# Attention in front of two expert layers: both heads of a pair in one matmul, v fetched once and the odd chunks' rows copied on chip

## The chip, the cores and the metric

One core of a Trainium2 chip runs the whole program. The metric is the device time in microseconds of one execution; lower is better. Engines are named as in the profile: TensorE (PE for matmuls, PEld for weight loads), VectorE (DVE), ScalarE (ACT), GpSimd (POOL) and SyncE (SP), which issues most DMAs.

## The reference, cut to what matters

The program is an attention over windows, followed by two expert layers. The change touches the attention alone:

```python
B, H, S, D = 4, 8, 768, 64
chunk, left_ctx, right_ctx, n_mem = 32, 16, 8, 8
scale = 1.0 / np.sqrt(D)
for c in range(S // chunk):                       # 24 chunks
    l_start = max(0, c * chunk - left_ctx)
    r_end = min(S, (c + 1) * chunk + right_ctx)
    k_full = concatenate([mem_k, k[:, :, l_start:r_end]], axis=2)   # 8 + up to 56 keys
    v_full = concatenate([mem_v, v[:, :, l_start:r_end]], axis=2)
    scores = scale * matmul(q_c, k_full.T)
    a = exp(scores - max(scores)); a = a / (sum(a) + 1e-9)
    out[:, :, c * chunk:(c + 1) * chunk] = matmul(a, v_full)
```

The attention output, 3072 tokens of 512 features (x1), goes through a soft mixture of 8 experts (weights w1a, w2a) and then a layer in which each token goes to two of 8 experts (w1b, w2b). All inputs and outputs are float32.

## The kernel before

**Pairs.** The 32 (batch, head) combinations are worked in 16 pairs of heads, four to a batch (`m` in the code is the pair in the batch, `g` its number). Head 0 of a pair has partitions 0 to 63, head 1 has 64 to 127. Batches 1 and 2 are in a hardware loop (`Fori`), 0 and 3 are written out.

**One pair, stage by stage.** SP loads q and k as 128-token tiles (L317) into a single buffer each. GpSimd reorders them so that both heads' features lie side by side (`reorder`, L468). TensorE turns the six q tiles and six k tiles (`turn_qk`, L572) into two PSUM banks, 4 tiles and 2 tiles. ScalarE copies the turned q into `qT` (L886) and copies the turned k into `kW` (L894, L904), a layout with one block of 64 keys per chunk: 8 memory keys and 56 window keys. Windows overlap, so each k column is copied up to twice, in nine copies. `scores` (L587) does 24 chunks x 2 heads matmuls on 64 rows x 32 columns of the array, 64 moving columns each, and after each second chunk `keep_clock` (L553) does a 128x128 f16 matmul whose result nobody reads. DVE masks the two edge windows (L1064, L1065), takes the maxima (L1067) and subtracts them (L1070). ScalarE takes the exponential (L912); DVE sums, adds epsilon and inverts (L1074 to L1077). TensorE turns the exponentials (`turn_a`, L601), ScalarE copies them to `aT` (L920), and `attend` (L616) multiplies with v, again 48 matmuls on 64x32 and 12 clock keepers. DVE's `norm` (L1083) multiplies with the inverse sums into `x1`.

**v.** DVE fills a v buffer with the memory rows of v, zeros elsewhere (`spread_memv`, L1099). SP then loads the windows (L338), chunk by chunk with their overlap: 56 rows for each of 24 chunks, in six DMAs a pair. There are two such buffers (`vW`).

**Order.** Each engine has its own queue in the order written out in the `step` functions. In step p, TensorE does scores of pair p+1, q turns of p+2, the turns of the exponentials of p, k turns of p+2, attend of p. ScalarE does the q copies of p+2, the a copies of p, the exponential of p+1, the k copies of p+2. DVE does the softmax of p+1, the norm of p and the memory spread of p+2. SP does q and k of p+2, v of p, memory v of p+1 and half a slot (1 MB) of expert weights (L357) in the first 12 pairs. GpSimd does only the reorders and, behind them, the zero fill of the output (L501) and of a table (L504), once the last scores are done (L498).

**Behind attention.** SP loads 36 MB of weights (L387) as slots come free; TensorE projects x1 (L655 to L675), makes the slot inputs (L701) and runs the first expert layer (L732, L761).

## Time and profile before

| | |
|---|---|
| Median of 3 runs | 758.82 us (754.58 to 764.75) |
| Profiled execution, its own time | 762.52 us |
| Its span | 760.8 us |
| Mean granted TensorE clock | 0.915 |
| Busy share of the span | PE 84%, DVE 44%, ACT 30%, POOL 24% |
| DMA | 117.5 MB, mean 154 GB/s |

The profile page gives the span in 40 slices of 19 us each: attention is the first 13. "PEclk" is the granted TensorE clock in tenths of full speed (2.4 GHz). Times are microseconds from the start of the span. A matmul in float32 shows as two records, a turn as one. The granted clock of the first 34 us has no record in the trace and is given as 1.00.

### The profile page before, as it was taken

The numbers are of one execution on the slowest core, as the hardware profiler recorded it, in microseconds if no ns is written. First come the engines' busy times: TensorE is split into PE (matmuls) and PEld (weight loads), VectorE is DVE, ScalarE is ACT, GpSimd is POOL, SyncE is SP. The second block draws the span as 40 slices with busy tenths as digits, with TensorE's granted clock in tenths as the row PEclk, the third lists the DMA queues.
The fourth block names the chain that finished last, engine by engine and source line by source line (L and its number), as shares of the span: only waits on it lengthen the run. The fifth ranks groups of instructions, "written<-read, shape, count | busy, mean of one in ns | idle before, by whom it ended". The sixth has DMA issues, their size and how long they took to land.

```text
span 760.8 us, 18972 instructions
## 1 busy us (share of the span) xinstructions
PE 642.0 (84%) x6916; PEld 357.9 (47%) x6917; DVE 332.4 (44%) x543; ACT 228.0 (30%) x616; POOL 184.6 (24%) x159
## 2 busy tenths in 40 slices
PE   5999999699998969766430899999989999999992
PEld 3566666366665526433100445445444545444441
DVE  2333334133434652156370465665555566531120
ACT  2422424042422220010020344443434443443341
POOL 2211101010102000004786032332332233322221
PEclk9998999599999989897655799999999999999997
DMA  7769677558539999999805836455454543343332
GB/s 154 221 163 187 173 193 182 160 139 194 93 60 308 106 317 395 397 408 409 313 10 124 175 42 152 58 137 120 79 139 62 120 78 52 44 52 41 43 48 33
DMA packets 120601, 117.51 MB, mean 154 GB/s; under 512 B 57600, under 2 KB 87088, under 8 KB 120544
## 3 DMA queue, kind: packets, MB, share of 16 engines
q1 hardware_dynamic: 109104, 93.80, 42.1%
q0 software_dynamic: 11440, 22.87, 19.8%
q8 instruction: 45, 0.74, 0.4%
q14 instruction: 12, 0.10, 0.1%
HBM read 91.79 MB, written 22.76 MB: 151 GB/s over the span
## 4 chain that ended last, share of the span: by engine, by line
PE 57%; DMA 21%; issue 10%; DVE 3%; SPq 3%; ACT 3%; POOL 0%; ACTq 0%; DVEq 0%; POOLq 0%
PE ps L831 21%; DMA out_dram<-logits,arena 9%; DMA out_dram<-comb,arena 9%; PE ps L553 9%; PE ps L587 7%; PE ps L616 7%; DMA arena<-in_moe_w_dram 3%; PE ps L572 3%; PE ps L822 2%; PE ps L655 2%; PE ps L732 1%; SPq L418 1%; SPq L433 1%; ACT arena L920 1%; PE ps L761 1%
## 5 line engine op out<-in xcount | busy, mean ns | idle before, releaser
L831 PE MATMUL ps<-arena 128*128 x1320 | 300.2, 381 | 4.3 <-issue 3.5
L831 PEld LDWEIGHTS ps<-arena 128*128 128x128 f16 x1320 | 125.8, 98 | 143.6 <-issue 11.4
L1385 DVE SCALAR_TENSOR_TENSOR arena<-ps,arena 128x1024 f16<-128x1024 f32 x55 | 67.3, 1224 | 171.4 <-ACT arena L998 171.4
L998 ACT ACTIVATE arena<-ps 128x512 f16<-128x512 f32 x110 | 59.7, 594 | 130.3 <-PE ps L822 130.3
L553 PE MATMUL ps<-ident 128*128 128x128 f16 x384 | 90.9, 237 | 0.6 <-issue 0.5
L587 PE MATMUL ps<-arena 64*32 64x64 f32 x1536 | 72.1, 248 | 11.1 <-issue 11.1
L531 POOL DMA_INDIRECT out_dram<-logits,arena x28 | 47.9, 1710 | 123.6 <-DMA out_dram<-comb,arena 75.1
L531 POOL DMA_INDIRECT out_dram<-comb,arena x27 | 47.8, 1770 | 115.5 <-DMA out_dram<-logits,arena 90.7
L616 PE MATMUL ps<-arena 64*32 64x64 f32 x1536 | 65.5, 228 | 5.2 <-ACT arena L920 5.0
L468 POOL COPY arena<-arena 128x768 f32<-128x768 f32 x32 | 26.5, 828 | 173.8 <-PE ps L572 156.1
L522 POOL DMA_INDIRECT slot_table<-arena,zeros x48 | 51.5, 1072 | 29.8 <-DVE zeros L1283 15.5
L886 ACT COPY arena<-ps 128x512 f32<-128x512 f32 (+1 forms) x32 | 14.6, 515 | 143.8 <-PE ps L572 143.8
L553 PEld LDWEIGHTS ps<-ident 128*128 128x128 f16 x384 | 37.0, 96 | 39.6 <-issue 8.8
L587 PEld LDWEIGHTS ps<-arena 64*32 64x32 f32 x1536 | 34.3, 113 | 27.4 <-issue 12.3
L793 PE MATMUL ps<-arena,soT 128*32 128x256 f32 x256 | 28.5, 479 | 19.1 <-issue 12.4
L1320 DVE TENSOR_REDUCE stat<-arena 128x1 f32<-128x2048 f32 x16 | 36.3, 2276 | 16.9 <-issue 16.9
L616 PEld LDWEIGHTS ps<-arena 64*32 64x32 f32 x1536 | 32.2, 105 | 21.5 <-issue 8.6
L1083 DVE TENSOR_TENSOR arena<-ps,stat 128x768 f32<-128x768 f32 (+1 forms) x16 | 15.3, 957 | 53.4 <-PE ps L616 53.4
L822 PEld LDWEIGHTS ps<-small,arena 128*128 x440 | 30.2, 98 | 17.3 <-issue 4.5
L822 PE MATMUL ps<-small,arena 128*128 128x128 f16 x440 | 35.6, 221 | 2.9 <-ACT small L990 2.8
L572 PE MATMUL ps<-ident,arena 128*128 128x128 f32 x192 | 34.1, 325 | 4.3 <-POOL arena L468 3.6
L1350 DVE SCALAR_TENSOR_TENSOR arena<-arena,stat 128x2048 f16<-128x2048 f32 x16 | 37.4, 2343 | 0.0
(212 smaller groups left out, 577.9 us busy)
## 6 DMA issues: line engine op xcount, KB each, us to landing
arena<-in_moe_w_dram SPq DMA_DIRECT2D x26, 2048.0 KB, 18.7
arena<-in_moe_w_dram SPq DMA_DIRECT2D x12, 1024.0 KB, 5.8
arena<-in_v_dram SPq DMA_DIRECT2D x32, 308.0 KB
out_dram<-zeros POOLq DMA_DIRECT2D x2, 3200.0 KB, 18.7
arena<-in_q_dram SPq DMA_DIRECT2D x16, 384.0 KB, 4.5
arena<-in_k_dram SPq DMA_DIRECT2D x16, 384.0 KB, 5.0
arena<-arena SPq DMA_DIRECT2D x16, 128.0 KB
slot_table<-trow POOLq DMA_DIRECT2D x1, 935.0 KB, 38.1
```

The costliest lines, as they stand in the source:

```text
L522: pool.indirect_dma_start(out=table, out_offset=bass.IndirectOffsetOnAxis(ap=posi[:, kk, t:t + 1], axis=0), in_=crow[:, t, kk, :], in_offs ...
L531: pool.indirect_dma_start(out=out, out_offset=bass.IndirectOffsetOnAxis(ap=tab[:, i, ROW - 1:ROW].bitcast(I32), axis=0), in_=ysb[i % 2], i ...
L553: mm(ps[:, bank, 3 * P:4 * P], ident[:, :].bitcast(F16)[:, 0:P], ident[:, :].bitcast(F16)[:, 0:P], start=True, stop=True)
L572: last = nc.tensor.transpose(psT[x % 2][:, t * P:(t + 1) * P], src[:, (x % 2) * 4 + t, :], ident[:, :])
L587: last = mm(psS[j * Q:(j + 1) * Q, h, t, :], qT[i][lo:lo + 64, c * CHUNK:(c + 1) * CHUNK], kW[i][lo:lo + 64, c + 1, :], start=True, stop=True)
L616: last = mm(psO[j * Q:(j + 1) * Q, h, t, :], aT[lo:lo + 64, c * CHUNK:(c + 1) * CHUNK], vW[i][lo:lo + 64, c, :], start=True, stop=True)
L822: last = mm(psH[par][:, c // 4, (c % 4) * P:(c % 4 + 1) * P], Gs[:, bass.ds(expert, 1), c * P:(c + 1) * P].rearrange("p o n -> p (o n)"), ...
L831: last = mm(psY[par], hT[par][:, ph, c, :], W2[:, bass.ds(expert, 1), pw, c, :].rearrange("p o n -> p (o n)"), start=(c == 0 and ph == 0 a ...
L998: nc.scalar.activation(hT[par][:, 0, 4 * n:4 * n + 4, :].rearrange("p c n -> p (c n)"), psH[par][:, n, :], ACT.Relu).then_inc(relu_act, 1)
L1320: V.tensor_reduce(wmax[:, n:n + 1], raw2[k][:, n * HALF:(n + 1) * HALF], AX, ALU.max, apply_absolute_value=True).then_inc(w2_peak, 1)
L1350: last = V.scalar_tensor_tensor(out=lo, in0=raw2[k][:, n * HALF:(n + 1) * HALF], scalar=sclW, in1=hi, op0=ALU.mult, op1=ALU.subtract)
L1385: V.scalar_tensor_tensor(out=hT[i % 2][:, 1].rearrange("p c n -> p (c n)"), in0=psH[i % 2].rearrange("p a n -> p (a n)"), scalar=0.0, in1= ...
```

## The change

Both heads of a pair share a matmul. `kB` holds the turned k of head 0 in partitions 0 to 63 of one half and that of head 1 in partitions 64 to 127 of the other half, zeros elsewhere, so one matmul on 128 rows with two stretches of 56 columns gives both heads' scores; windows are read as overlapping slices of one padded row, so k is copied once, by head. The memory keys lie the same way in `mkB`, and six matmuls of 128 tokens give their scores. `vB` is laid out the same way for v: rows by head, 128 columns for the two heads' features, zeros in the other head's half. An even chunk's block (8 memory rows and the window's 56) is fetched from HBM; an odd chunk's block is copied on chip from halves of the two even blocks beside it, head 0 by DVE, head 1 by ScalarE (`move_v`). GpSimd writes the memory rows of v into all blocks afterwards (`spread_memv`), and attend waits for that. `keep_clock` is gone. `qT` and `kB` have one buffer instead of two. On ScalarE the k copies stand ahead of the next pair's exponential. GpSimd's spread of pair g stands behind the reorder of pair g+2. The norm is two operations, one for each PSUM bank.

```diff
-        vW = [at(3, i * 24 * D, 24 * D).rearrange("p (c d) -> p c d", d=D) for i in range(2)]
-        raw = [at(3, 3072 + i * HP, HP).rearrange("p (h t d) -> p h t d", h=2, t=ST) for i in range(2)]
-        qn, kn = [at(3, 4608 + i * HP, HP).rearrange("p (t c) -> p t c", t=ST) for i in range(2)]
-        qT = [at(3, 6144 + i * HP, HP) for i in range(2)]
         CH = S // CHUNK
-
-        kW = [at(11, i * (CH + 2) * KEYS, (CH + 2) * KEYS).rearrange("p (c k) -> p c k", k=KEYS)
-              for i in range(2)]
-        aT = at(11, 2 * (CH + 2) * KEYS, HP)
+        PADDED = LEFT + S + RIGHT
+
+
+        EV, VB = CH // 2, CH + 1
+        vB = [at(3, i * VB * P, VB * P).rearrange("p (c n) -> p c n", n=P) for i in range(2)]
+        raw = [at(3, 2 * VB * P + i * HP, HP).rearrange("p (h t d) -> p h t d", h=2, t=ST) for i in range(2)]
+        mkB = at(3, 2 * VB * P + 2 * HP, 2 * P).rearrange("p (h n) -> p h n", h=2)
+        kB = at(11, 0, 2 * PADDED).rearrange("p (h n) -> p h n", h=2)
+        qT = at(11, 2 * PADDED, HP)
+        aT = at(11, 2 * PADDED + HP, HP)
+        qn, kn = [x.rearrange("p (t c) -> p t c", t=ST)
+                  for x in (at(11, 2 * PADDED + 2 * HP, HP), small[:, 256:256 + HP])]
         Eb = [x[:, :, :].rearrange("p t s -> p (t s)") for x in (logits, comb)]
...
-        psS = ps[:, 2:4, 0:ST * KEYS].rearrange("p h (t k) -> p h t k", k=KEYS)
+        psS = ps[:, 2:4, 0:3 * P].rearrange("p n (t h k) -> p n t h k", t=3, h=2)
         psA = [ps[:, 4 + i, 0:3 * P] for i in range(2)]
-        psO = ps[:, 6:8, 0:ST * D].rearrange("p h (t d) -> p h t d", d=D)
+        psO = ps[:, 6:8, 0:3 * P].rearrange("p n (t h d) -> p n t h d", t=3, h=2)
...
                 g = b * PPB + m
                 i = m % 2
-                sp.wait_ge(memv_spread, g + 1)
+                if not (isinstance(b, int) and b == 0 and m < 2):
+                    sp.wait_ge(pv_done, g - 1)
                 for h in range(2):
                     lo = h * 64
+                    own = slice(lo, lo + D)
                     base = (g * 2 + h) * (S * D)
                     for dst, src in (
-                            (vW[i][lo + NM:lo + KEYS, 1:CH - 1, :],
-                             bass.AP(v_h.tensor, base + (CHUNK - LEFT) * D,
-                                     [[D, WIN], [CHUNK * D, CH - 2], [1, D]])),
-                            (vW[i][lo + NM + LEFT:lo + KEYS, 0, :],
-                             bass.AP(v_h.tensor, base, [[D, WIN - LEFT], [1, D]])),
-                            (vW[i][lo + NM:lo + KEYS - RIGHT, CH - 1, :],
-                             bass.AP(v_h.tensor, base + ((CH - 1) * CHUNK - LEFT) * D,
-                                     [[D, WIN - RIGHT], [1, D]]))):
+                            (vB[i][lo:lo + 64, EV + 1:VB - 1, own],
+                             bass.AP(v_h.tensor, base + (64 - NM - LEFT) * D,
+                                     [[D, 64], [64 * D, EV - 1], [1, D]])),
+                            (vB[i][lo + NM + LEFT:lo + 64, EV, own],
+                             bass.AP(v_h.tensor, base, [[D, 64 - NM - LEFT], [1, D]])),
+                            (vB[i][lo:lo + NM + LEFT, VB - 1, own],
+                             bass.AP(v_h.tensor, base + (S - NM - LEFT) * D, [[D, NM + LEFT], [1, D]]))):
                         sp.dma_start(dst, src).then_inc(v_loaded[i], 16)
             def load_memv(b, m):
                 g = b * PPB + m
                 i = m % 2
-                if isinstance(b, int) and b == 0 and m < 2:
-                    sp.wait_ge(mvn_zeroed, 2)
-                else:
+                if not (isinstance(b, int) and b == 0 and m < 2):
                     sp.wait_ge(memv_spread, g - 1)
                 for h in range(2):
                     sp.dma_start(mvn[i][h * 64:h * 64 + NM, :],
...
             load_qk(0, 1)
+            sp.wait_ge(vb_zeroed, 1)
             load_v(0, 0)
             load_v(0, 1)
...
+                    if n == 0 and not first:
+                        if not (isinstance(b, int) and b == 0 and m < 3):
+                            pool.wait_ge(memv_spread, g - 2)
                     if not first:
                         pool.wait_ge(qk_turned, g * 4 - 2 + 2 * n)
...
+            def spread_memv(b, m, after):
+
+                g, i = b * PPB + m, m % 2
+                if not (isinstance(b, int) and b == 0 and m == 0):
+                    pool.wait_ge(memv_spread, g)
+                pool.wait_ge(v_moved_dve, g + 1)
+                pool.wait_ge(v_moved_act, g + 1)
+                pool.wait_ge(memv_loaded[i], (b * (PPB // 2) + m // 2 + 1) * 32)
+                pool.wait_ge(k_ordered, after)
+                pool.sem_inc(pool_passed, 1)
+                nc.gpsimd.tensor_copy(vB[i][0:NM, 0:CH, 0:D],
+                                      mvn[i][0:NM, :].unsqueeze(1).to_broadcast([NM, CH, D])
+                                      ).then_inc(memv_half, 1)
+                pool.wait_ge(memv_half, g + 1)
+                pool.sem_inc(pool_passed, 1)
+                nc.gpsimd.tensor_copy(vB[i][64:64 + NM, 0:CH, D:2 * D],
+                                      mvn[i][64:64 + NM, :].unsqueeze(1).to_broadcast([NM, CH, D])
+                                      ).then_inc(memv_spread, 1)
...
             reorder(0, 2)
+            spread_memv(0, 0, 3)
+            pool.wait_ge(memv_spread, 1)
...
             reorder(0, 3)
+            spread_memv(0, 1, PPB)
...
             with pool.Fori(1, B) as b:
                 for m in range(PPB):
                     reorder(b, m)
+                    spread_memv(*((b, m - 2) if m >= 2 else (b - 1, m + PPB - 2)), b * PPB + m + 1)
+            spread_memv(B - 1, PPB - 2, PAIRS)
+            spread_memv(B - 1, PPB - 1, PAIRS)
             pool.wait_ge(scores_done, PAIRS)
...
-
-            def keep_clock(bank):
-
-
-                mm(ps[:, bank, 3 * P:4 * P], ident[:, :].bitcast(F16)[:, 0:P], ident[:, :].bitcast(F16)[:, 0:P],
-                   start=True, stop=True)
...
                 pe.sem_inc(pe_passed, 1)
+                for t in range(ST):
+                    mm(psS[:, t // 3, t % 3, :, 0:NM], qT[:, t * P:(t + 1) * P],
+                       mkB[:, :, bass.ds(g * NM, NM)], start=True, stop=True)
                 for c in range(CH):
                     t, j = c // CPT, c % CPT
-                    for h in range(2):
-                        lo = h * 64
-                        last = mm(psS[j * Q:(j + 1) * Q, h, t, :], qT[i][lo:lo + 64, c * CHUNK:(c + 1) * CHUNK],
-                                  kW[i][lo:lo + 64, c + 1, :], start=True, stop=True)
-                    if c % 2 == 0:
-                        keep_clock(2)
+                    last = mm(psS[j * Q:(j + 1) * Q, t // 3, t % 3, :, NM:KEYS],
+                              qT[:, c * CHUNK:(c + 1) * CHUNK], kB[:, :, c * CHUNK:c * CHUNK + WIN],
+                              start=True, stop=True)
                 last.then_inc(scores_done, 1)
...
                 pe.wait_ge(v_loaded[i], (b * (PPB // 2) + m // 2 + 1) * 96)
                 if not (isinstance(b, int) and b == 0 and m == 0):
                     pe.wait_ge(x1_ready, g)
+                pe.wait_ge(memv_spread, g + 1)
                 pe.wait_ge(a_copied, g * 2 + 2)
                 pe.sem_inc(pe_passed, 1)
                 for c in range(CH):
                     t, j = c // CPT, c % CPT
-                    for h in range(2):
-                        lo = h * 64
-                        last = mm(psO[j * Q:(j + 1) * Q, h, t, :],
-                                  aT[lo:lo + 64, c * CHUNK:(c + 1) * CHUNK],
-                                  vW[i][lo:lo + 64, c, :], start=True, stop=True)
-                    if c % 2 == 0:
-                        keep_clock(6)
+                    last = mm(psO[j * Q:(j + 1) * Q, t // 3, t % 3, :, :], aT[:, c * CHUNK:(c + 1) * CHUNK],
+                              vB[i][:, c // 2 + (1 - c % 2) * EV, :], start=True, stop=True)
                 last.then_inc(pv_done, 1)
...
+            act.wait_ge(kw_zeroed, 1)
             act.wait_ge(mkT_done, 1)
-            nc.scalar.copy(mkT[:, :], ps[:, 2, 0:P]).then_inc(mkT_ready, 1)
-            act.wait_ge(mkT_ready, 1)
+            for h in range(2):
+                own = slice(h * 64, h * 64 + 64)
+                nc.scalar.copy(mkB[own, h, :], ps[own, 2, 0:P]).then_inc(mkT_ready, 1)
...
                 g, i = b * PPB + m, m % 2
-                if not (isinstance(b, int) and b == 0 and m < 2):
-                    act.wait_ge(scores_done, g - 1)
+                if not (isinstance(b, int) and b == 0 and m < 1):
+                    act.wait_ge(scores_done, g)
                 for x in range(2):
                     act.wait_ge(qk_turned, g * 4 + (x + 1))
                     tiles = (4, 2)[x]
-                    nc.scalar.copy(qT[i][:, x * 4 * P:(x * 4 + tiles) * P]
...
             def copy_k(b, m):
-                g, i = b * PPB + m, m % 2
-                nc.scalar.copy(kW[i][:, 1:CH + 1, 0:NM],
-                               mkT[:, bass.ds(g * NM, NM)].unsqueeze(1).to_broadcast([P, CH, NM]))
+                g = b * PPB + m
+                if not (isinstance(b, int) and b == 0 and m < 1):
+                    act.wait_ge(scores_done, g)
                 for x in range(2):
                     act.wait_ge(qk_turned, g * 4 + (x + 3))
...
+                    first, tiles = x * 4 * P, (4, 2)[x]
+                    for h in range(2):
+                        own = slice(h * 64, h * 64 + 64)
+                        last = nc.scalar.copy(
+                            kB[own, h, LEFT + first:LEFT + first + tiles * P].rearrange(
+                                "c (u p s) -> c u s p", p=P, s=2),
+                            psT[x][own, 0:tiles * P].rearrange("c (u s p) -> c u s p", p=P, s=2))
                     last.then_inc(k_copied, 1)
...
+            def move_v(b, m):
+
+                i = m % 2
+                act.wait_ge(v_loaded[i], (b * (PPB // 2) + m // 2 + 1) * 96)
+                nc.scalar.copy(vB[i][64:96, 0:EV, D:2 * D], vB[i][96:128, EV:VB - 1, D:2 * D])
+                nc.scalar.copy(vB[i][96:128, 0:EV, D:2 * D], vB[i][64:96, EV + 1:VB, D:2 * D]
+                               ).then_inc(v_moved_act, 1)
+
             def step(b, m, last=False):
                 ahead = not (last and m >= PPB - 2)
                 after = (b, m + 2) if m + 2 < PPB else (b + 1, m + 2 - PPB)
                 if ahead:
                     copy_q(*after)
                 copy_a(b, m)
+                if ahead:
+                    copy_k(*after)
                 if not (last and m == PPB - 1):
                     exp(*((b, m + 1) if m + 1 < PPB else (b + 1, 0)))
-                if ahead:
-                    copy_k(*after)
-
-            act.wait_ge(kw_zeroed, 1)
+                if not (last and m == PPB - 1):
+                    move_v(*((b, m + 1) if m + 1 < PPB else (b + 1, 0)))
+
             copy_q(0, 0)
             copy_k(0, 0)
             copy_q(0, 1)
             copy_k(0, 1)
             exp(0, 0)
+            move_v(0, 0)
...
-                V.tensor_tensor(
-                    x1[:, bass.ds(b * ST, ST), m * P:(m + 1) * P].rearrange("p t (h d) -> p h t d", h=2),
-                    psO, ri[i].rearrange("p (t h) -> p h t", h=2).unsqueeze(3).to_broadcast([P, 2, ST, D]),
-                    ALU.mult).then_inc(x1_ready, 1)
+                for n in range(2):
+                    last = V.tensor_tensor(
+                        x1[:, bass.ds(b * ST + n * 3, 3), m * P:(m + 1) * P].rearrange(
+                            "p t (h d) -> p t h d", h=2), psO[:, n],
+                        ri[i][:, n * 6:n * 6 + 6].rearrange("p (t h) -> p t h", h=2).unsqueeze(3).to_broadcast(
+                            [P, 3, 2, D]), ALU.mult)
+                last.then_inc(x1_ready, 1)
+
+            def move_v(b, m):
+
+                i = m % 2
+                dve.wait_ge(v_loaded[i], (b * (PPB // 2) + m // 2 + 1) * 96)
+                V.tensor_copy(vB[i][0:32, 0:EV, 0:D], vB[i][32:64, EV:VB - 1, 0:D])
+                V.tensor_copy(vB[i][32:64, 0:EV, 0:D], vB[i][0:32, EV + 1:VB, 0:D]).then_inc(v_moved_dve, 1)
...
                 norm(b, m)
-                if not (last and m >= PPB - 2):
-                    spread_memv(*((b, m + 2) if m + 2 < PPB else (b + 1, m + 2 - PPB)))
-
-            def spread_memv(b, m):
-
-                g, i = b * PPB + m, m % 2
-                dve.wait_ge(memv_loaded[i], (b * (PPB // 2) + m // 2 + 1) * 32)
-                V.tensor_copy(vW[i], mvn[i].unsqueeze(1).to_broadcast([P, CH, D])).then_inc(memv_spread, 1)
-
-            for i in range(2):
-                V.memset(mvn[i], 0.0).then_inc(mvn_zeroed, 1)
-            V.memset(at(11, 0, 2 * (CH + 2) * KEYS), 0.0).then_inc(kw_zeroed, 1)
-            dve.wait_ge(mvn_zeroed, 2)
-            spread_memv(0, 0)
-            spread_memv(0, 1)
+                if not (last and m == PPB - 1):
+                    move_v(*((b, m + 1) if m + 1 < PPB else (b + 1, 0)))
+
+            V.memset(at(11, 0, 2 * PADDED), 0.0)
+            V.memset(mkB, 0.0).then_inc(kw_zeroed, 1)
+            V.memset(at(3, 0, 2 * VB * P), 0.0).then_inc(vb_zeroed, 1)
+            move_v(0, 0)
             softmax(0, 0)
```

## Rows read from the trace of the kernel before

**Rows 1.** The page, parts 2 and 4: granted clock by slice; chain by line.
```profile
PEclk9998999599999989897655799999999999999997
...
PE ps L831 21%; DMA out_dram<-logits,arena 9%; DMA out_dram<-comb,arena 9%; PE ps L553 9%; PE ps L587 7%; PE ps L616 7%; DMA arena<-in_moe_w_dram 3%; PE ps L572 3%; PE ps L822 2%; PE ps L655 2%; PE ps L732 1%; SPq L418 1%; SPq L433 1%; ACT arena L920 1%; PE ps L761 1%
```

**Rows 2.** Timeline, 202 to 210: start us, us, engine, line, operation, tiles, count [idle before].
```profile
202.27 0.88 PE L572 MATMUL ps<-ident,arena 128*128 128x128 f32 x6
...
203.81 0.86 ACT L920 COPY arena<-ps 128x384 f32<-128x384 f32 x2
204.66 0.84 ACT L912 ACTIVATE comb<-comb 128x768 f32<-128x768 f32 x1
...
204.93 0.30 PE L616 MATMUL ps<-arena 64*32 64x64 f32 x4 [0.29 <-ACT arena L920]
...
205.53 0.95 DVE L1074 TENSOR_REDUCE stat<-comb 128x12 f32<-128x768 f32 x1 [0.91 <-ACT comb L912]
...
205.65 1.76 ACT L904 COPY arena<-ps 128x256 f32<-128x256 f32 x9
...
206.72 0.23 DVE L1077 RECIPROCAL stat<-stat 128x12 f32<-128x12 f32 x1
...
209.81 0.25 PE L616 MATMUL ps<-arena 64*32 64x64 f32 x2
```

**Rows 3.** Chain of waits in attention: start us, us, engine and line.
```profile
12.92 0.43 PE ps L587 x4
...
22.14 1.54 PE ps L572 x6
...
40.85 0.04 PE ps L616 x2
...
197.40 0.04 PE ps L616 x2
...
241.54 0.97 DVE arena L1083
```

**Rows 4.** Chain of waits behind attention, same columns.
```profile
290.16 1.75 PE ps L761 x64
...
297.92 22.04 DMA arena<-in_moe_w_dram
```

**Rows 5.** Timeline of GpSimd, end of attention.
```profile
227.99 3.09 POOL L501 DMA_DIRECT2D out_dram<-zeros  x2 [22.36 <-PE ps L587]
```

**Rows 6.** Windows: stretch, length, busy of PE, PEld, DVE, ACT, POOL; clock; DMA share; GB/s.
```profile
230.00:241.60 11.60, 10.54 (x217) 6.52 (x209) 3.96 (x5) 1.70 (x3) 3.62 (x2) 1.00 0.99 326
```

**Rows 7.** Groups of TensorE by shape: busy us, mean ns | idle before.
```profile
L803 PE MATMUL ps<-small,tri 128*128 128x8 f32 x2 | 0.6, 356 | 6.5 <-DVE small L1252 6.5
```

**Rows 8.** Groups of ScalarE by shape.
```profile
L886 ACT COPY arena<-ps 128x512 f32<-128x512 f32 x16 | 10.1, 630 | 143.8 <-PE ps L572 143.8
...
L886 ACT COPY arena<-ps 128x256 f32<-128x256 f32 x16 | 6.4, 400 | 0.0
```

**Rows 9.** Groups of DVE by shape.
```profile
L1127 DVE COPY arena<-ps 128x384 f32<-128x384 f32 x8 | 4.5, 558 | 5.3 <-PE ps L675 5.2
...
L1103 DVE MEMSET arena<- 128x3328 f32 x1 | 2.8, 2832 | 0.6 <-issue 0.6
...
L1225 DVE COPY arena<-arena 128x768 f32<-128x768 f32 x1 | 0.6, 560 | 0.0
```

**Rows 10.** Groups of GpSimd by shape.
```profile
L468 POOL COPY arena<-arena 128x768 f32<-128x768 f32 x32 | 26.5, 828 | 173.8 <-PE ps L572 156.1 <-DMA arena<-in_q_dram 15.0 <-DMA arena<-in_k_dram 2.7
```

**Rows 11.** DMA queues, 212 to 224: packets, MB, share of 16 engines.
```profile
q1 hardware_dynamic: 2752, 0.68, 34.7%
```

**Rows 12.** Windows in attention, columns as in rows 6.
```profile
66.00:68.00 2.00, 0.99 (x20) 0.57 (x20) 1.64 (x2) 0.00 (x0) 0.00 (x0) 1.00 0.73 188
...
76.00:78.00 2.00, 2.00 (x11) 1.78 (x9) 0.43 (x1) 1.73 (x4) 0.62 (x1) 0.50 0.86 349
78.00:80.00 2.00, 2.00 (x36) 1.10 (x35) 1.36 (x3) 2.00 (x11) 0.83 (x1) 0.78 0.66 197
```

27 lines of the change are left out of this document (12 added, 15 removed).

## The prediction, on record before the result

> **What bounds the kernel now.** I read the page first. The granted clock in 40 slices and the chain of waits by line [rows 1] say that the head of the span, attention, hangs on TensorE: the chain names the score matmuls (L587), the attend matmuls (L616), the clock-keeping matmuls (L553) and the turns (L572), and hardly a copy. The timeline of one pair [rows 2] shows the pace: q turns begin at 202.27, attend runs from 204.93 to about 209.9, and in the chain [rows 3] the attend before it ends at 197.4, where the scores begin that last to the turns at 202.27. 2.65 + 4.95 + 4.9 make 12.5, and one attend ends 12.5 after the other; with pairs that wait a little 12.7. DVE ends its softmax tail at 206.95 and ScalarE its k copies at 207.41; both then wait. GpSimd has only two copies. Attention ends at 242.5 (241.54 + 0.97) and pair 0 at 40.9 [rows 3]: 15 pairs in 201.6, which is 15 x 12.7 = 190.5 plus some 11 us, stalls and stretches at half clock.
>
> **Behind attention** TensorE first waits for DMA at 297.9, for 22 us [rows 4]. The zero fill of the output starts on GpSimd at 227.99, when the last scores are done [rows 5], and fills the DMA engines from 230 to the end of attention and on [rows 6]. So work of the DMA engines pushed past the end of attention is paid in full, and an earlier end of attention is gained in full.
>
> **TensorE after.** Per pair go 48 score and 48 attend matmuls on 64 rows and 24 clock keepers: about 2 x 4.95 us. In come 24 + 24 matmuls on 128 rows x 32 columns and six of the shape 128*128 with 16 moving columns for the memory keys. The nearest row is L761 [rows 4], 128*32 with 128 f32 columns: 64 records, two per matmul, in 1.75 us, so 0.055 us a matmul. 24 make 1.3 us; the scores move 112 columns, and I take 1.3 too. The memory matmuls are not in the trace. L803 is nearest [rows 7], one 128*128 f32 matmul of 8 columns in 0.6 us, a lone one. Bounds: 6 x 0.055 = 0.3 (all hidden like small ones) and 6 x 0.6 = 3.6; I take 1.6, a little under the middle, since six in a row overlap. Turns stay: 18, six in 0.88 [rows 2], 2.6. Sum 2.9 + 1.3 + 2.6 = 6.8 us, so TensorE would no longer bind alone.
>
> **ScalarE after.** Out: the copy of the memory keys and nine k copies, from the exponential's end at 205.50 to 207.41 [rows 2]. In: two 512-column and two 256-column copies on 64 partitions. The q copies of these two sizes take 0.63 and 0.40 alone and 0.92 as a pair [rows 8], so 1.85. Two v moves of 768 columns: the exponential of 768 columns took 0.84 [rows 2], so 1.7. With q copies 0.92, a copies 0.86 and the exponential: 6.2 us. **DVE:** the spread goes, the norm becomes two of 384 columns, 0.56 each, and two moves of 768 come at 0.56 each [rows 9]; with two passes of 768 before the exponential, which I put at the 0.95 of L1074, and the tail's 1.42 that is 5.9 with the gaps. **GpSimd:** two reorders of 0.83, and two new spreads of 1536 elements on 8 partitions. By L468's 768 columns in 0.828 [rows 10] one takes 1.6. Bounds: 0.1, if the time goes with the partitions (0.83 x 2 / 16), and no upper one from a row, which is a rival below. With the hand-off between the two, 3.3 us.
>
> **DMA.** In a stretch with nothing but one pair's v, 2752 packets kept the engines busy 34.7% of 12 us, 4.16 us [rows 11]. After, v is 2 x 768 = 1536 packets: 2.3 us. The early weights (1.05 MB) and q and k (0.79 MB) at the 326 GB/s of the zero fill [rows 6] are 3.2 and 2.4. Sum 7.9 us a pair in the 12 pairs that carry weights. SP issues as many DMAs as now. Its v loads wait for the end of attend two pairs before instead of DVE's spread, a little earlier. Its wait for the memory v is now for GpSimd's spread; behind it queue the weights and the q and k of four pairs on, which are wanted more than a pair later.
>
> **The ring.** What is on the path is a ring over two pairs. Scores of pair g+1 done; to the end of the a copies 2.40 (202.27 to 204.67 [rows 2]); k copies, now ahead of the exponential, 1.85; exponential 0.85; DVE's sum, add and reciprocal 1.42 (205.53 to 206.95); norm of pair g 1.12; DVE's v move for g+1 1.12; GpSimd's spread 3.3; attend g+1 1.35; scores g+3 2.9. That is 16.3, with five hand-offs at 0.08 between engines 16.7 us for two pairs, **8.35 a pair**. Every engine's own sum is below it. ScalarE's v moves (1.7) lie beside DVE's tail and norm, and the k copies' place is on the ring: placed ahead they free the scores nothing waits for, and delay the exponential by 1.85. The old order would make the ring 1.85 shorter only as far as DVE's first half of softmax and TensorE's own queue allow, and I count neither.
>
> **Head.** At the start the turns of pair 0 run as now. DVE's clears grow from 3328 to 8240 columns, by 2.83 us for 3328 [rows 9] from 2.8 to 7.0; v loads wait for it to about 9, which is when they start now behind q and k, so nothing. Scores 0 begin at 12.9 [rows 3] and take 5.5 at the low clock, turns of pair 1 3.1 with their copy waits, its k copies 1.3, scores 1 5.5, three sets of turns 4.6 and attend 0 at low clock 2.6: 35.6. If the clock rises on the way, as it does at 34 now, about 33. The copies, the exponential, the v moves and the spread of pair 0 (0.9 + 1.7 + 3.3) lie beside scores 1 and the turns. So 33 against 40.9.
>
> **Tail.** GpSimd's last spread is now ahead of the zero fill in its queue, and it ends 2.5 us before attention does; 1.55 of that is the issue of the first fill. So of the 11.6 us of fill that now lie inside attention [rows 6] 10.5 come behind it. Those are lost.
>
> **Sum.** 33 + 7.5 rings x 16.7 = 158, plus 10 us for the stalls that the 15 pairs have now: 168. 242.5 - 168 = 74.5, less 10.5 is 64. The profiled execution is 762.5; it gives 698.5. The median of the three runs is 3.7 below it, inside their spread of 10 us; I leave that aside and say **700**.
>
> **Rivals.**
> (a) *The clock.* The clock keepers go, and TensorE now waits about 1.5 us a pair. At present a half-idle stretch, 66 to 68, is followed by a granted clock of 0.50, 1.2 GHz, still there at 76 to 78 though TensorE never waits [rows 12]. The first pairs have no clock record, but six turns take 1.54 there [rows 3] against 0.88, so they run low too. If it is low for one ring in three, a low ring costs: turns 4.6, attend 2.6, scores 2.3 + 3.2, 12.7 a pair, 25.4 a ring, 8.7 more. 2.5 rings make 22 us: 721. If it stays low all through, 35 + 15 x 12.7 = 225, 7 us gained after the fill: 755, no change that counts. For it: nothing keeps the clock up any more. Against: the new matmuls use all 128 rows, and in the rises that I see the turns of 128*128 run, as at 76 to 80 [rows 12]; after, they are 4.6 of 12.7 us at the low clock and TensorE never waits there. Chances by these rows: one ring in three 0.20, all through 0.13. The Trainium skill, TensorE: Matmul & The Clock Gate, Part 4, says that transposes don't count as busy time for the clock. By that rule alone the low clock would stay and the time would be 755; the trace disagrees in so far as the clock came back during turns.
> (b) *DMA binds.* If the v packets, now 64 partitions at a time, cost no less in sum than now (4.16), a pair needs 9.75: 1.4 x 12 = 17 us more, 715. The bytes speak against it. 0.07.
> (c) *GpSimd's spread is slow* (the other side). No GpSimd copy in the trace reads a broadcast or uses few partitions. Two copies at x each put 2x + 0.1 into the ring; level with now is an end of attention at 232, (232 - 43) / 7.5 = 25.2 us a ring, which is x = 5.9 us, near four times my price; from there it decides. At 8 us: ring 29.5, end 264, time 795. 0.04.
> (d) *The change doesn't do what it says for TensorE:* the four column positions don't overlap with outputs in pieces of 56 columns and inputs from two stretches. At four times 0.055 a pair is 5.3 + 5.3 + 1.6 + 2.6 = 14.8: end 255, time 785. L761 speaks against, though its operands are contiguous. 0.03.
>
> **Chances and range.** Forecast 0.53, then as above. Within 2% is about what a measurement of this kernel can't tell from no change, that is above 743.6. Faster: 0.53 + 0.20 + 0.07 and a sixth of the low-clock case, 0.82. Same 0.11, slower 0.07. Low end: a spread of 0.1 and memory matmuls of 0.3 take 4.3 off the ring, then the ring is 6.2 a pair and the 7.9 of DMA binds: 33 + 118 + 10 = 161, 692; I go to 686 for fewer stalls. High end: (a) at one ring in three with part of (b): 735.
>
> **What would show it.** Right: attention ends near 168; turns of successive pairs stand 7.5 to 9.5 apart; the spreads last 1.5 to 1.8 each and attend starts within 0.2 of the second; zero fill begins about when attention ends, and the first long DMA wait of TensorE grows by about 10. Wrong: a granted clock of 0.5 through attention (a); GpSimd idle ahead of each spread and v landing after the norm (b); a spread of over 3 us (c); score matmuls at 0.2 each (d).

## The result and the profile after

The changed kernel takes **700.9 us** (median of 4 runs, 690.8 to 704.5) against 758.0 (4 runs) of the kernel before: ratio 0.917, 95% interval 0.901 to 0.932. The ratios here leave out runs over 1.5% above the shortest of their kernel, so they can lie a little below or above what the medians give (700.9 / 758.0 is 0.925). In a later comparison it was timed again: 709.0 against 764.3, ratio 0.928 (0.922 to 0.934). The forecast was 700. The profiled execution took 700.4, with a span of 698.5; before it was 762.5, with a span of 760.8.

Two stretches answer to two parts of the sum. The first ends with attention, at DVE's last norm. From the timeline of DVE, 160 to 180 us (start, duration, engine, line):

```profile
172.73 1.02 DVE L1122 TENSOR_TENSOR arena<-ps,stat 128x384 f32<-128x384 f32 x2 [6.72 <-PE ps L645]
```

Attention ends at 172.73 + 1.02 = 173.8 instead of 242.5 [rows 3]: 68.7 us sooner. Behind it the kernel takes 698.5 - 173.8 = 524.7 instead of 760.8 - 242.5 = 518.3: 6.4 us more. The chain of waits of the changed kernel, 225 to 265 us (start, duration, what), holds the piece of weights that was 297.92 and 22.04 before [rows 4]:

```profile
236.71 22.08 DMA arena<-in_moe_w_dram
```

These 22 us are time of the DMA in the chain, and not time in which TensorE stands still, as the prediction read them. How long TensorE stands is in its own timeline, in the brackets. The changed kernel, and then the kernel before:

```profile
248.33 3.64 PE L759 MATMUL ps<-arena,small 128*32 128x256 f32 x32 [5.60 <-DMA arena<-in_moe_w_dram]
...
258.83 3.32 PE L759 MATMUL ps<-arena,small 128*32 128x256 f32 x32 [4.19 <-DMA arena<-in_moe_w_dram]
```

```profile
320.00 3.64 PE L732 MATMUL ps<-arena,small 128*32 128x256 f32 x32 [4.45 <-DMA arena<-in_moe_w_dram]
```

So the first expert layer waits 9.8 us for its weights instead of 4.4, and the piece of the chain ends 85.1 us after attention's end instead of 77.5. From the page, the granted clock and the DMA engines' share in 40 slices of 17.5 us:

```profile
PEclk9899789996989979875559999999999999999997
DMA  5789978931999999990573455444364643333332
```

Attention is the first ten slices. The clock dips there and comes back, as it did before [rows 1]; its longest dip, behind attention, was there before too. Slices 3 to 8 of the DMA line are the news: nearly full until the early weights are all issued, then 3 and 1, then full again behind attention.

**One pair, where v is on time.** The timeline of all engines, 115.5 to 125.5 us; brackets hold the idle time before a group and what ended it; lines left out are marked:

```profile
117.00 1.52 PE L645 MATMUL ps<-arena 128*32 128x128 f32 x48 [2.54 <-POOL arena L497]
...
118.45 1.51 PE L614 MATMUL ps<-arena 128*128 x12
...
118.81 0.83 ACT L953 COPY arena<-arena 32x768 f32<-32x768 f32 x1 [1.49 <-DMA arena<-in_v_dram]
118.89 1.02 DVE L1122 TENSOR_TENSOR arena<-ps,stat 128x384 f32 x2
...
119.89 1.36 PE L618 MATMUL ps<-arena 128*32 128x112 f32 x48
...
120.51 0.55 DVE L1134 COPY arena<-arena 32x768 f32<-32x768 f32 x1
...
121.18 0.87 PE L602 MATMUL ps<-ident,arena 128*128 128x128 f32 x6
121.35 1.46 POOL L492 COPY arena<-small 8x1536 f32<-8x1536 f32 x1 [2.71 <-DVE arena L1134]
...
122.68 0.85 ACT L947 COPY arena<-ps 128x384 f32<-128x384 f32 x2
...
123.05 1.46 POOL L497 COPY arena<-small 8x1536 f32<-8x1536 f32 x1 [0.25 <-POOL arena L492]
123.41 2.06 ACT L930 COPY arena<-ps 64x512 f32<-64x512 f32 x4
124.69 0.90 PEld L645 LDWEIGHTS ps<-arena 128*32 128x32 f32 x33 [1.49 <-issue]
124.72 1.03 PE L645 MATMUL ps<-arena 128*32 128x128 f32 x29 [1.28 <-POOL arena L497]
```

One follows the releasers backwards: attend (L645) starts when GpSimd's second spread (L497) ends, the first spread (L492) waits for DVE's v move (L1134), and that stands behind DVE's norm (L1122). ScalarE's v move (L953) did wait 1.49 us for DMA, but it was done before DVE's. That is the ring of the prediction. The attend starts of the pairs 8, 9 and 10 are 108.03, 117.00 and 124.72: 16.69 us for two pairs, forecast 16.7. It isn't typical: of the fourteen such stretches of two pairs only this one and the next, which overlaps with it (16.41), come out near the ring; the others take 17.6 to 21.4.

**Where v is late.** Over all of attention the attends start between 31.37 and 169.46, 138.1 / 15 = 9.2 us apart, not 8.35. The waits of 0 to 200 us, summed by engine and line, name two limits: GpSimd's wait for DVE's v move (47.2 us in this profile) and the v moves' wait for DMA (ScalarE's L953, 17.2 us). In a second profile of the same kernel, that of run x14, the two are nearly equal (for whom: us, times, longest):

```profile
PE ps L645 <- POOL arena L497: 31.2, 15, 4.3
POOL arena L492 <- DVE arena L1134: 29.9, 8, 5.5
ACT arena L953 <- DMA arena<-in_v_dram: 28.0, 10, 4.8
```

The timeline of SyncE's queue in the changed kernel shows the other limit, first in the middle and then at the end of attention:

```profile
71.13 0.78 SPq L325 DMA_DIRECT2D arena<-in_q_dram  x1
72.01 0.48 SPq L325 DMA_DIRECT2D arena<-in_k_dram  x1
72.68 5.66 SPq L347 DMA_DIRECT2D arena<-in_v_dram  x6
78.53 0.76 SPq L355 DMA_DIRECT2D small<-in_mem_v_dram  x2
79.50 0.41 SPq L364 DMA_DIRECT2D arena<-in_moe_w_dram  x1
80.18 0.83 SPq L325 DMA_DIRECT2D arena<-in_q_dram  x1
...
145.70 3.28 SPq L347 DMA_DIRECT2D arena<-in_v_dram  x6
151.21 0.62 SPq L355 DMA_DIRECT2D small<-in_mem_v_dram  x2
```

The same six v loads take 5.66 us to issue in the middle and 3.28 at the end, and in the middle the queue has hardly a gap. Windows of the changed kernel (busy time of PE, PEld, DVE, ACT, POOL, then clock, DMA share, GB/s) show what else differs:

```profile
44.00:92.00 48.00, 37.91 (x636) 33.77 (x636) 27.33 (x52) 28.86 (x53) 23.80 (x22) 0.89 0.93 243
92.00:140.00 48.00, 37.45 (x698) 33.16 (x697) 32.65 (x65) 32.53 (x59) 22.96 (x21) 0.96 0.91 242
140.00:156.00 16.00, 13.28 (x241) 11.67 (x241) 8.43 (x18) 11.40 (x21) 7.12 (x6) 0.89 0.27 56
```

The DMA engines are busy 0.93 and 0.91 of the time while the weights go out, and 0.27 afterwards. At 9.2 us a pair that is 8.5 us of DMA a pair, where the forecast had 7.9. They move 243 GB/s at that share; the zero fill moved 326 at 0.99 [rows 6]. v by itself is not what is dearer than forecast. Between 144 and 156 us hardly anything but v is moved; the queue there (packets, MB, share of the 16 engines):

```profile
q1 hardware_dynamic: 2466, 0.60, 22.0%
```

That is 2.64 us for 2466 packets, so 1.6 us for the 1536 of a pair, where the forecast had 2.3. The Trainium skill, DMA: Bandwidth & Descriptors, Specifications, wants at least 512 bytes per transfer for line rate. v's packets have 256 bytes, and this row agrees: some 230 GB/s for the time that the engines were busy, against 326 / 0.99 = 329 of the fill.

So the questions for experiments were: is it the ring or the stretch of full DMA that sets 9.2; what did each part of the change bring; what does the clock cost; and what would a moved zero fill give back. The total has a loose end of its own: from the first to the last of the 55 adds of the last loop (L567) it is 316.4 us in the profile of the changed kernel, 316.2 before, and 316 to 325 in the other profiles, with the same code there. So I read the end of attention and the start of the first add (370.7 after, 433.0 before) beside the totals. The second profile of the changed kernel has attention's end at 171.7 and the first add at 372.4.

### The profile page after: what moved, and what is told of

Read it like the earlier page. It is cut to its first block, busy times and chain, and to the rows that moved or that the text cites. A ratio compares the mean times of both kernels' runs of the same rounds, so it can differ in the third digit from the quotient of the medians.

```text
span 698.5 us, 15628 instructions
## 1 busy us (share of the span) xinstructions
PE 543.5 (78%) x5188; PEld 326.7 (47%) x5189; DVE 340.2 (49%) x575; ACT 255.0 (37%) x553; POOL 230.1 (33%) x191
## 4 chain that ended last, share of the span: by engine, by line
PE 49%; DMA 20%; POOL 11%; issue 7%; DVE 6%; ACT 4%; SPq 2%; POOLq 0%; ACTq 0%; DVEq 0%
PE ps L858 28%; POOL slot_table L558 7%; DMA out_dram<-comb,arena 7%; DMA out_dram<-logits,arena 6%; DMA arena<-in_moe_w_dram 3%; PE ps L849 3%; PE ps L645 2%; PE ps L614 2%; PE ps L759 2%; ACT arena L930 2%; PE ps L682 2%; PE ps L618 2%; DMA arena<-in_k_dram 2%; POOL arena L492 2%; PE ps L788 2%
## 5 line engine op out<-in xcount | busy, mean ns | idle before, releaser
L567 POOL DMA_INDIRECT out_dram<-logits,arena x28 | 49.1, 1755 | 124.4 <-DMA out_dram<-comb,arena 71.2
L567 POOL DMA_INDIRECT out_dram<-comb,arena x27 | 46.0, 1706 | 115.5 <-DMA out_dram<-logits,arena 82.6
L558 POOL DMA_INDIRECT slot_table<-arena,zeros x48 | 51.2, 1066 | 29.4 <-DVE zeros L1323 15.1
L645 PE MATMUL ps<-arena 128*32 128x128 f32 x768 | 31.5, 326 | 31.0 <-POOL arena L497 30.6
L492 POOL COPY arena<-small 8x1536 f32<-8x1536 f32 x16 | 23.3, 1458 | 61.6 <-DVE arena L1134 47.2
L645 PEld LDWEIGHTS ps<-arena 128*32 128x32 f32 x768 | 26.6, 131 | 34.3 <-issue 34.3
L1044 ACT ACTIVATE small<-arena,stat 128x1 f32 (+1 forms) x55 | 16.2, 294 | 62.8 <-PE ps L858 40.3
L930 ACT COPY arena<-ps 64x512 f32<-64x512 f32 (+1 forms) x64 | 32.2, 503 | 2.4 <-PE ps L602 1.4
L844 PE MATMUL ps<-ident,small 128*128 128x128 f16 x55 | 12.2, 221 | 26.2 <-ACT small L1021 25.8
L614 PE MATMUL ps<-arena 128*128 128x16 f32 (+1 forms) x192 | 28.1, 287 | 5.4 <-ACT arena L930 3.9
L614 PEld LDWEIGHTS ps<-arena 128*128 128x128 f32 x192 | 26.7, 220 | 9.7 <-issue 9.7
L820 PE MATMUL ps<-arena,soT 128*32 128x256 f32 x256 | 20.1, 472 | 13.5 <-DMA arena<-in_moe_w_dram 13.3
```

What stands on the lines that cost most here:

```text
L492: nc.gpsimd.tensor_copy(vB[i][0:NM, 0:CH, 0:D], mvn[i][0:NM, :].unsqueeze(1).to_broadcast([NM, CH, D])).then_inc(memv_half, 1)
L558: pool.indirect_dma_start(out=table, out_offset=bass.IndirectOffsetOnAxis(ap=posi[:, kk, t:t + 1], axis=0), in_=crow[:, t, kk, :], in_offs ...
L567: pool.indirect_dma_start(out=out, out_offset=bass.IndirectOffsetOnAxis(ap=tab[:, i, ROW - 1:ROW].bitcast(I32), axis=0), in_=ysb[i % 2], i ...
L614: mm(psS[:, t // 3, t % 3, :, 0:NM], qT[:, t * P:(t + 1) * P], mkB[:, :, bass.ds(g * NM, NM)], start=True, stop=True)
L645: last = mm(psO[j * Q:(j + 1) * Q, t // 3, t % 3, :, :], aT[:, c * CHUNK:(c + 1) * CHUNK], vB[i][:, c // 2 + (1 - c % 2) * EV, :], start=T ...
L930: last = nc.scalar.copy(kB[own, h, LEFT + first:LEFT + first + tiles * P].rearrange("c (u p s) -> c u s p", p=P, s=2), psT[x][own, 0:tiles ...
```

## The experiments

**x1: ScalarE's old order.** The k copies stand behind the next pair's exponential again.

```diff
                 copy_a(b, m)
-                if ahead:
-                    copy_k(*after)
                 if not (last and m == PPB - 1):
                     exp(*((b, m + 1) if m + 1 < PPB else (b + 1, 0)))
+                if ahead:
+                    copy_k(*after)
```

> The changed kernel with ScalarE's old order: the next pair's exponential ahead of the k copies. Ring theory (softmax, v move, spread, attend, scores; 16.7 us for two pairs): the exponential leaves the shadow of the k copies, so the ring is up to 1.85 us shorter; in about half of the pairs DVE's first half ends no earlier than the copies, so some 7 us faster than the changed kernel, about 693. Rival, v loads: where the move waits for v, the exponential's place is worth nothing; where it doesn't, as above: 697 to 701. Rival, TensorE waits for the k copies instead: 705 or more.

Measured: 706.5 us, ratio 0.926 (0.923 to 0.930), between the changed kernel's two ratios, and not the 693 that was expected first. Attends 9.14 apart, attention ends at 172.8, first add 373.4. Its waits, 0 to 200 us:

```profile
POOL arena L492 <- ACT arena L954: 45.1, 13, 6.1
...
PEld ps L614 <- issue: 24.3, 16, 2.3
```

The exponential comes earlier, and the wait only changes its name: GpSimd now waits for ScalarE's v move (L954), which stands behind the k copies, and TensorE (its weight loads for L614) waits ahead of the scores, for the k copies as I read it: the view says only "issue". That is the case that the expectation had at 705 or more. The place of the k copies is worth nothing that shows in this kernel. Whether the 1.85 us lie in the ring where it alone sets the pace, this run doesn't tell, since DMA is nearly as full here (shares of 0.84 and 0.94 in the same two windows).

**x2: the kernel before without its clock keepers**, nothing else changed.

```diff
-                    if c % 2 == 0:
-                        keep_clock(2)
...
-                    if c % 2 == 0:
-                        keep_clock(6)
```

> The kernel before, only the clock keepers taken out. Ring theory (the gain comes from shorter matmuls and the ring): the clock falls to half in most of attention, a pair costs about as much as with the keepers, 750 to 765. Rival, the keepers alone: 24 of them at 0.16 us are 3.9 us a pair, 58 us in 15 pairs; if the clock stays up without them, this kernel comes out at about 700 and the new matmul shapes gave nothing.

Measured: 714.4, 722.4, 740.1 and 747.9 us in four runs (median 731.2), against 762.0 of the kernel before beside them; the profile is of the shortest. There attention ends at 194.2, 48.3 us sooner than before, at attends 10.9 apart. Windows of that profile:

```profile
44.00:92.00 48.00, 29.37 (x939) 24.88 (x938) 23.27 (x39) 19.31 (x63) 6.62 (x8) 0.68 0.97 226
92.00:140.00 48.00, 22.63 (x738) 20.12 (x739) 21.38 (x36) 16.43 (x57) 6.62 (x8) 0.75 0.86 197
```

So leaving out 24 small matmuls a pair brings between 14 and 48 of the change's 57 us: 31 by the medians, 44 by the mean of the two shorter runs. The run is too scattered for one figure, but it is a large part. The expectation (750 to 765) was wrong, though the clock did fall, to 0.68 and 0.75. In the profile one sees what is full then: DMA share 0.97, and GpSimd waits 113.4 us for q loads in all. The v windows' overlap (2752 packets a pair [rows 11]) had been hidden under TensorE. The rest of the change makes v's fetch smaller and the matmuls fewer; attention ends another 20 us sooner with both (173.8). No run has one of the two without the other, so their shares stay open.

**x4: DVE's v move in its wait for the exponential**, so that it leaves the ring.

```diff
+                if not (isinstance(b, int) and b == 0 and m == 0):
+                    move_v(b, m)
                 dve.wait_ge(exp_done, g + 1)
...
                 norm(b, m)
-                if not (last and m == PPB - 1):
-                    move_v(*((b, m + 1) if m + 1 < PPB else (b + 1, 0)))
```

> The changed kernel, DVE's v move taken from behind the norm into DVE's wait for the exponential. Ring theory: sum, add, reciprocal (1.42), norm (1.02) and the move (1.1) leave the path ahead of the spread, which then waits for ScalarE's v move, 1.7 us behind the exponential; ring 1.9 us shorter, 7.5 x 1.9 = 14 us, about 686. Rival, v loads bind: the move stands waiting for v ahead of the softmax tail, so nothing gained where v is late, 697 to 705, and the wait of DVE for v grows above the 7 us it has.

Measured: 706.2 us, ratio 0.927 (0.922 to 0.932): as the changed kernel. Attends 8.98 apart, attention ends at 169.1. The largest waits are now GpSimd's for ScalarE's v move (51.2 us, 15 times) and DVE's own v move for DMA (34.1 us, 12 times, instead of 6.9). As I read it, a shorter ring ran into late v. The first add came at 368.2, 2.5 us earlier, and the last loop, 323.4 us in this profile, gave even that back.

**x5: one spread left out** (head 0's memory rows of v are not written).

```diff
-                nc.gpsimd.tensor_copy(vB[i][0:NM, 0:CH, 0:D],
-                                      mvn[i][0:NM, :].unsqueeze(1).to_broadcast([NM, CH, D])
-                                      ).then_inc(memv_half, 1)
-                pool.wait_ge(memv_half, g + 1)
-                pool.sem_inc(pool_passed, 1)
```

> Leaves out the first of the two spreads of memory v (head 0's 8 rows; its wait goes too), so 1.6 us leave every ring of pair g. Reference point: changed kernel, attention ends at 173.8 of 698.5, attends 9.2 us apart on the mean, 16 of them. Theory R (the prediction's ring of two pairs, 16.7 us, sets the pace): 0.8 us per pair less, attention ends near 161, total about 688. Theory Q (from 45 to 140 us SyncE's queue sets the pace: its DMA issues stand back to back there, 8.6 to 9 us per pair, 5.2 to 6 us of them the six v loads): the pairs in that stretch stay at 9, only the 5 or 6 outside it gain, attention ends at 168 to 172, total 695 to 701.

Measured: 701.8 us, ratio 0.917 (0.912 to 0.923). The attends from 56.69 to 130.83 stay 9.3 apart; those ahead and behind gain, and attention ends at 167.6, just short of theory Q's 168 to 172 and far from theory R's 161. So in the middle the ring doesn't set the pace. The opposite edit, more spreads instead of fewer (x3), has no time.

**x9: the early weights issued behind attention.** `load_early` leaves SyncE's step, and all twelve stand ahead of the noise load.

```diff
-                if not last:
-                    load_early(b, m)
...
             sp.wait_ge(scores_done, PAIRS)
+            for b in range(B - 1):
+                for m in range(PPB):
+                    load_early(b, m)
```

> The 12 weight loads of 1024 KB that go out one per pair in the first three batches are issued behind attention instead. During attention 0.41 us of issue and 1024 of 2176 KB per pair leave. Theory D (SyncE's issues are slow because the transfers behind them are: without the weights, in the last batch, six v loads are issued in 3.3 us instead of 5.2 to 6, at a DMA share of 0.2 to 0.3): v issue stays near 3.3, no waits for v, the ring of 16.7 sets the pace everywhere, attention ends at 160 to 166. Theory I (the issue of each DMA costs SyncE that time by itself): only 0.4 us per pair less, 12 pairs, attention ends near 169. Theory R: attention ends at 173 as before. Behind attention the 12 MB take about 31 us at 400 GB/s, part of it in time in which DMA is idle anyway: total 700 to 730 in every theory, so the attention's end is the reading.

Measured: 731.9 us, with attention ending at 166.5 instead of 173.8. Its windows:

```profile
44.00:92.00 48.00, 37.63 (x720) 33.44 (x724) 31.48 (x63) 34.08 (x64) 26.59 (x25) 1.00 0.63 151
92.00:140.00 48.00, 39.76 (x678) 35.49 (x667) 28.22 (x55) 31.08 (x56) 23.84 (x22) 0.86 0.53 124
```

DVE's and ScalarE's moves wait 5.8 us for v in all, instead of 24.1, and the attends from 58.87 to 91.70, at full clock, are 8.21 apart: a ring of 16.4. The clock doesn't explain this: x8, further down, has the full clock and a DMA share of 0.93 from 58.8 to 95.8, and its attends are 9.3 apart there (with eight small matmuls a pair in TensorE's wait). In x9 the attend at 91.70 is at the low clock, and the next comes 11.1 us after it, 3 us late. So the middle pairs wait for DMA, and the ring of the prediction stands right behind it. Not all of theory D held: the six v loads still take 3.4 to 5.7 us to issue up to 92 us and 3.2 to 3.8 behind that, and attention ended half a microsecond past D's range. The total shows why the weights are early: with 12 MB more behind attention the first add comes 28 us later (398.5).

**x15: x9 and x5 together.** DMA light and one spread.

> x9 (no weight loads during attention: DMA share 0.53 to 0.63, no wait for v, attention ends at 166.6, 31.2 for the first attend and 8.74 us apart behind it) with x5's edit (head 0's spread of memory v left out, its rows are not written). With DMA out of the way theory R must show: the ring of two pairs loses 1.6 us, attends 8.74 - 0.8 = 7.9 apart, attention ends near 154 to 157. If the ring doesn't set the pace even then (TensorE's own work at the low clock, or another chain): attention ends at 163 to 167 as in x9, and the ring of the prediction is wrong as the second limit.

Measured: 711.0 us. Attends from 31.46 to 144.35, 7.53 apart; attention ends at 148.6, 18 us before x9's. From the timeline of TensorE:

```profile
70.14 1.52 PE L641 MATMUL ps<-arena 128*32 128x128 f32 x48 [0.73 <-POOL arena L493]
...
77.96 1.52 PE L641 MATMUL ps<-arena 128*32 128x128 f32 x48 [1.18 <-POOL arena L493]
```

By the forecast 12 of the 18 us are the 1.6 of the spread in 7.5 rings; against x9's 8.21 at full clock it is 0.7 a pair, 10 us. I put the rest to the clock, by its windows: 1.00 from 44 to 140 us, where x9 had 0.86 in the second half. No run separates that. The same edit that moved nothing in the middle of x5 moves the pairs here. Ahead of these two attends TensorE waits only 0.7 and 1.2 us.

**x10: ScalarE issues the memory v and weight loads** at the end of its step, SyncE the rest.

```diff
-                if not (last and m == PPB - 1) and not (isinstance(b, int) and b == 0 and m == 0):
-                    load_memv(*((b, m + 1) if m + 1 < PPB else (b + 1, 0)))
-                if not last:
-                    load_early(b, m)
...
+                if ahead:
+                    load_memv(*after)
+                if not last:
+                    load_early(b, m)
```

> Memory v's two loads and the early weight load of each pair are issued by ScalarE at the end of its step instead of SyncE: 1.2 to 1.4 us of 8.7 leave SyncE's queue, the same bytes are moved, and ScalarE's step gets some 1.2 us longer (6.2 to 7.4, still under 9). Theory I (SyncE's issue time binds from 45 to 140 us): the 11 pairs there go from 9.2 to about 8.3, attention ends near 164, total about 690. Theory D (the transfers bind): the v issues just get longer by what was taken away, attention ends at 172 to 175, total 698 to 703. Theory R: ScalarE is on the ring with 1.2 us more, attention ends 175 to 183, total 700 to 710.

Measured: 710.6 us, ratio 0.928 (0.921 to 0.935), attends 9.58 apart, attention ending at 178.9 (in the profile of one of its longer runs). SyncE's queue issues only q, k and v then, with gaps of some microseconds in it, and nothing came of it; attention's end is where theory R had it. That speaks against theory I, that SyncE's own issue time binds; but ScalarE's longer step lies in the ring, so the run doesn't tell the two apart cleanly. x9 does it better.

**x8: eight small matmuls in TensorE's wait for the spread.**

```diff
-                pe.wait_ge(v_loaded[i], (b * (PPB // 2) + m // 2 + 1) * 96)
                 if not (isinstance(b, int) and b == 0 and m == 0):
                     pe.wait_ge(x1_ready, g)
+                pe.sem_inc(pe_passed, 1)
+                keep_clock(6, 8)
+                pe.wait_ge(v_loaded[i], (b * (PPB // 2) + m // 2 + 1) * 96)
```

> Adds eight 128x128 f16 matmuls of the identity per pair on TensorE in its wait for the spread, ahead of attend (0.24 us each in the kernel before, so about 1.9 us, into a wait of 1.9 us on the mean). Theory C (the low clock between 76 and 100 us and from 156 us on costs: attend 2.8 instead of 1.5, memory matmuls 2.7 instead of 1.5, scores 2.4 instead of 1.3): the granted clock goes to 0.95 and more in attention, some 5 pairs get 2 to 3 us back, attention ends 160 to 168. Theory Q (DMA from 45 to 140 us sets the pace, the low clock lies beside it): granted clock up, attends still 9 apart from 45 to 140, attention ends 170 to 174. If the keepers don't fit into the wait: up to 1 us per pair more, attention ends near 185.

> The changed kernel itself, so that the other runs have it beside them on the same chip. All theories: 697 to 705, attention ends 170 to 176, the first add of the last loop starts near 370 (370.7 in its first profile), and the 55 adds behind it take 316 to 325 us whatever comes before them (so far 316.4, 319.3, 320.0, 323.4, 323.5, 324.2, 325.3 in seven kernels): the time of the first add is the sharper reading.

Measured: 708.3 us, ratio 0.924 (0.915 to 0.932) with them, 709.0, ratio 0.928 (0.922 to 0.934) without. The windows of x8 and of the changed kernel's second profile (x14), each from 44 to 92 us, in this order:

```profile
44.00:92.00 48.00, 36.02 (x711) 32.04 (x700) 28.87 (x57) 29.50 (x55) 23.88 (x22) 1.00 0.92 237
```

```profile
44.00:92.00 48.00, 37.46 (x645) 32.91 (x635) 27.91 (x55) 28.51 (x54) 23.11 (x21) 0.89 0.89 226
```

In these 48 us the clock was granted in full instead of 0.89, and attention ended at 172.9 against 171.7. So in the stretch where DMA is full, a low clock costs nothing that shows. Outside it the run says nothing: its attends at 142.65, 160.23 and 168.65 are still at the low clock.

**x7: the zero fill and the table's fill issued by SyncE** right behind the last v load, ahead of its wait for the end of attention.

```diff
+            sp.wait_ge(dz, 3)
+            rows = out.shape[0] // P
+            for h in range(2):
+                sp.dma_start(out.rearrange("(i p) n -> p i n", p=P)[:, :, h * 256:(h + 1) * 256],
+                               zeros[:, :].unsqueeze(1).to_broadcast([P, rows, 256])).then_inc(out_zeroed, 16)
+            sp.wait_ge(const_ready, 2)
+            sp.dma_start(table.rearrange("(i p) c -> p i c", p=P),
+                           trow[:, :].unsqueeze(1).to_broadcast([P, TILES, ROW])).then_inc(table_cleared, 16)
             sp.wait_ge(pv_done, PAIRS)
...
-            pool.wait_ge(scores_done, PAIRS)
-            rows = out.shape[0] // P
-            for h in range(2):
-                pool.dma_start(out.rearrange("(i p) n -> p i n", p=P)[:, :, h * 256:(h + 1) * 256],
-                               zeros[:, :].unsqueeze(1).to_broadcast([P, rows, 256])).then_inc(out_zeroed, 16)
...
```

> The zero fill of out (2 x 3200 KB) and the slot table's fill are issued by SyncE right behind the last v load (153 us + 3.3 us = about 156) instead of by GpSimd behind its last spread (169.2 and 172.3). The DMA share from 140 to 172 us is 0.08 to 0.3, so the fill (19 us) lies where DMA is idle, and the weights behind attention start in a free queue. If the fill is what delayed the weights (my prediction's tail term, 10.5 us forecast, 6.6 measured): total 6 to 13 us less, about 690. If the tail is set by something else (weights waiting for attention's slots): no change, 699 to 702. Nothing is to happen to attention itself, unless the fill delays the last v load.

Measured: 696.5 us, ratio 0.911 (0.906 to 0.916). First add at 359.4, that is 186.9 us behind attention's end of 172.5, where the changed kernel has 196.9 in its first profile and 200.7 in its second, and the kernel before had 190.5. TensorE waits 1.6 us for the weights of L759 instead of 9.8. So the fill is what delays the weights. The 10 to 14 us are not the prediction's tail term itself, which is the 6.4 to 10.2 between 190.5 and the changed kernel: x7 takes the whole fill out of the way, and the kernel before had some of it behind attention too. The last loop took 324.2 in this profile and 316.4 in the other, so the total shows less.

**x12: x7, and four early weight loads moved into the last batch**; **x13** adds x8's matmuls. The diff shows what x12 has beyond x7.

```diff
-                if not last:
+                if last:
+                    load_early(1 + m // 2, m % 2 * 2)
+                elif m % 2 or isinstance(b, int):
                     load_early(b, m)
```

> As x7 (zero fill and table issued by SyncE behind the last v load), and four of the twelve early weight loads (1024 KB each) are moved from pairs 4, 6, 8, 10 to pairs 12 to 15, where the DMA share was 0.1 to 0.3. Theory Q: the middle pairs move 1664 KB on the mean instead of 2176, v is issued faster there (5.8 us towards 4.5), attends 8.7 apart instead of 9.1, attention ends 168 to 171 unless the fill gets in the way; the weights behind attention land earlier as the same bytes are packed into less idle DMA time: first add at 350 to 358 (x7: 359.4, changed kernel 370.7), total 686 to 694. Theory R: attention as before, first add 355 to 360 from the packing alone.

> x12 with the eight keepers of x8 per pair. With DMA lighter in the middle, theory C gives 3 to 8 us more than x12 (attention ends 160 to 166, first add 348 to 355); if the keepers only hide beside DMA, the same as x12.

Measured: x12 **688.4 us**, ratio 0.901 (0.893 to 0.908); x13 692.8, ratio 0.905 (0.897 to 0.912). The changed kernel beside them had 709.0, ratio 0.928 (0.922 to 0.934), so x12 beats both kernels and is 20.6 us below the changed one. Attention ends at 167.7, the first add starts at 354.3. The window of 140 to 156 us and the chain of x12, 225 to 255 us:

```profile
140.00:156.00 16.00, 11.30 (x216) 10.04 (x220) 10.93 (x22) 10.43 (x18) 5.85 (x4) 0.93 0.81 239
```

```profile
226.75 2.71 SPq L397
229.50 19.42 DMA arena<-in_moe_w_dram
248.97 2.00 PE ps L790 x64
```

The DMA piece of the chain ends at 248.9 instead of 258.8, and the DMA share before attention's end is 0.81 instead of 0.27. No byte was taken away; the transfers lie in time in which DMA had been idle. Of the 16 to 18 us by which the first add is earlier than in the changed kernel's two profiles, x7's edit alone had brought 11 to 13. Small matmuls on top (x13) again bring nothing that shows.

## Why the prediction was right, step by step

The mechanism of the forecast is the one that the runs show: the pace of a pair falls from TensorE's 12.7 us to a ring through GpSimd's spread, with DMA close behind. That the total came out within 1 us of the forecast is partly luck. Attention ended 5.8 us later than forecast (173.8 against 168), the tail lost 4.1 us less than forecast (6.4 against 10.5) in that profile, and the two nearly cancel; the later comparison has 709.0. One term had about the right size for another reason.

- **TensorE, 6.8 us a pair.** Measured in full clock: attend 1.52, memory matmuls 1.51, scores 1.36, turns 0.87 + 0.82 + 0.87: 6.95. The bound from 0.3 to 3.6 for the memory matmuls was wide, the value taken (1.6) good. The four column positions do overlap (rival d falls).
- **The copies.** Spread 1.46 each (1.6 forecast; rival c needed 5.9), v moves 0.83 on ScalarE and 0.55 on DVE (0.84, 0.56), k copies 2.06 (1.85), norm 1.02 (1.12). The 1.85 came from taking a 512-column and a 256-column copy at 0.92 together; [rows 8] has 0.63 + 0.40 = 1.03, and twice that is what they take.
- **The ring, 16.7.** 16.69 and 16.41 in the two stretches where nothing else was late, 16.4 in x9, and it gets shorter with the spread (x15).
- **The order on ScalarE, nothing.** x1 agrees for the whole kernel, but it ran where DMA is full and doesn't test the 1.85 in the ring.
- **The head, 33.** Attend of pair 0 starts at 31.37 and lasts 1.5.
- **15 pairs.** Forecast 125 for the rings and 10 for "the stalls that the 15 pairs have now", 135; measured 138.1. The 10 were carried over from the kernel before without a cause. In their place the runs show late v in the middle pairs and pairs at the low clock; with the weights out of the way (x9) attention ends at 166.5, 5 to 7 us sooner. The last attend, at the low clock, and its norm add 4.3 us behind the last start; the forecast had no term for them.
- **DMA, 7.9 a pair**, was the mis-sized term: 8.5, above the ring's 8.35, so DMA does set the pace of the middle pairs. Rival b (0.07, forecast 9.75 and 715) had that outcome by another mechanism: its condition, that v's packets cost 4.16 us as before, isn't met, since a pair's v takes 1.6. What is dearer is the rest, 6.9 us instead of 5.6: the 326 GB/s of the fill was too good a rate for q, k and weights in that mixture. In x9, without the weights, it is 0.60 of 8.2 us, 4.9 a pair, for q, k and v from 58.9 to 91.7 us.
- **The clock (rival a).** It did fall to the low level: six of the sixteen attends are wholly or partly at it, which is about the one ring in three that rival a priced at 22 us. One of them in the changed kernel, from the timeline of TensorE:

```profile
77.99 2.54 PE L645 MATMUL ps<-arena 128*32 128x128 f32 x48 [1.98 <-POOL arena L497]
80.46 2.75 PE L614 MATMUL ps<-arena 128*128 x12
83.14 2.47 PE L618 MATMUL ps<-arena 128*32 128x112 f32 x48
85.54 1.54 PE L602 MATMUL ps<-ident,arena 128*128 128x128 f32 x6
86.87 1.49 PE L631 MATMUL ps<-ident,logits 128*128 128x128 f32 x6
88.15 1.02 PE L602 MATMUL ps<-ident,small 128*128 128x128 f32 x6
```

  This pair takes 11.13 us (forecast 12.7 for a low pair). The six turns at 88.15 already take 1.02 instead of 1.54: the granted clock rises at 88.5, after 7.6 us of other matmuls and 3 us of turns. In two other low pairs, from 41.09 and from 99.05, it is back in the memory matmuls right behind attend. In [rows 12] the turns end at 78.2, and the clock rises at 78.9, in the attend behind them and not in the turns, as the prediction read it; at 34 us, in the kernel before, it does rise in turns. So the forecast from the rule that the prediction weighed, a clock that stays low and 755 us, is not borne out. Whether turns count for the clock stays open: before each rise other matmuls had run as well. The 22 us were not paid, and what the prediction didn't have is that a low pair costs little where DMA sets the pace (x8).
- **The tail, 10.5 lost.** From attention's end to the first add it is 190.5 before, and 196.9 and 200.7 in the two profiles of the changed kernel: 6.4 and 10.2 lost. x7 shows that the fill is the cause. The sign that was to show it was read from the chain's 22 us; in TensorE's own wait for the weights of the first expert layer it is 4.4 before and 9.8 after.

## What to carry to other kernels

When filler work is taken from the engine that binds, look at what it had been covering: in x2 the DMA traffic under it is nearly full at once, at a share of 0.97. A pace of 9.2 made of two limits of 8.4 and 8.5 answers little to shortening one of them (x4, x5); take one away altogether (x9), and the other shows. Where DMA is nearly full in one stretch and idle in the next, moving transfers into the idle stretch brought more (x7 and x12, 16 to 18 us of the first add) than any edit of the compute order that was tried here.

## What the runs showed of the hardware

- The issue of a v load on SyncE's queue takes 0.55 us when the DMA engines are at a share of 0.27, and 0.94 when they are at 0.93 (six v loads: 3.28 and 5.66 us). At 0.63 (x9) it takes 0.56 to 0.95. In x12, with the fill queued ahead, one issue lasted 15.47 us.
- A GpSimd copy takes its time by columns, hardly by partitions: 8 x 1536 in 1.46 us, 128 x 768 in 0.82. So do ScalarE's copies: 64 x 512 in 0.62, against 0.63 for 128 x 512 [rows 8].
- The 55 indirect adds at the end start mostly 4.7 to 7.1 us apart, and in each profile that I read add by add, four or five of the gaps are 9 to 10 us long; their sum varied by 9 us between kernels with the same code there. I did not look for the cause.
